# A recurrent layer with two networks: where the pieces of x lie in SBUF, relative to the weights

**Trace summary.** The page is one execution under the profiler, slowest core; times in us unless marked ns, Lnnn a source line. Parts: engine busy times, 40 slices in busy tenths (PEclk is TensorE's granted clock), DMA queues, the critical chain, the costliest instruction groups (busy, mean ns, idle before and its releaser), DMA issues.

```text
span 1055.6 us, 17238 instructions
## 1 busy us (share of the span) xinstructions
PE 1010.7 (96%) x5760; PEld 884.7 (84%) x5760; DVE 630.4 (60%) x1083; ACT 251.6 (24%) x500; POOL 493.3 (47%) x548
## 2 busy tenths in 40 slices
PE   4778989899999999999999999999999999999998
PEld 4678988888888888888888888888788888888887
DVE  8978798987776877687787777444331312121221
ACT  1233312222122121312122212323331212121211
POOL 7655586767574756565756757121020201011111
PEclk9789999999999999999999999999999999999999
DMA  6533212303111221204030310211301010101000
GB/s 198 161 94 105 77 54 68 93 30 117 34 65 57 85 65 43 76 1 137 11 108 12 117 33 4 90 45 47 118 1 60 1 60 9 51 15 45 22 7 30
DMA packets 36216, 64.56 MB, mean 61 GB/s; under 512 B 4928, under 2 KB 22720, under 8 KB 36160
## 3 DMA queue, kind: packets, MB, share of 16 engines
q1 hardware_dynamic: 30288, 52.12, 15.4%
q10 hardware_dynamic: 5872, 11.80, 3.8%
HBM read 54.46 MB, written 9.44 MB: 61 GB/s over the span
## 4 chain that ended last, share of the span: by engine, by line
PE 84%; DVE 6%; POOL 5%; issue 3%; ACT 1%; DMA 0%; SPq 0%; POOLq 0%; DVEq 0%
PE ps_sc L477 9%; PE ps_acc L459 8%; PE ps_acc L461 8%; PE ps_acc L460 8%; PE ps_gate L459 6%; PE ps_val L459 5%; PE ps_val L461 5%; PE ps_gate L460 5%; PE ps_gate L461 5%; PE ps_val L460 5%; PE ps_desk L500 4%; PE ps_sc L460 2%; PE ps_sc L459 2%; PE ps_sc L461 2%; POOL kT L1119 2%
## 5 line engine op out<-in xcount | busy, mean ns | idle before, releaser
L477 PE MATMUL ps_sc<-rB,kT 128*128 128x128 f32 x1152 | 161.5, 287 | 25.8 <-DVE A L900 12.4
L477 PEld LDWEIGHTS ps_sc<-rB,kT 128*128 128x128 f32 x1152 | 154.9, 200 | 37.2 <-DVE rB L877 19.6
L1119 POOL TENSOR_TENSOR kT<-kT,wT 128x256 f32<-128x256 f32 x168 | 142.9, 851 | 86.0 <-PE ps_sc L477 58.1
L1184 POOL TENSOR_TENSOR h_lo<-h2f,h_hi 128x512 fp32r<-128x512 f32 x36 | 46.4, 1290 | 253.6 <-ACT h_hi L822 253.6
L1091 POOL TENSOR_TENSOR h_lo<-act_h,h_hi 128x512 fp32r<-128x512 f32 (+1 forms) x83 | 98.1, 1182 | 109.5 <-ACT h_hi L676 104.4
L1124 POOL TENSOR_TENSOR rB<-rB,wT 64x256 f32<-64x256 f32 x144 | 120.0, 833 | 11.3
L877 DVE TENSOR_TENSOR rB<-rB,wT 64x256 f32<-64x256 f32 x144 | 96.5, 675 | 37.8 <-PE ps_sc L477 28.4
L459 PE MATMUL ps_gate<-x_hi,wg_hi 128*128 128x512 f32 (+1 forms) x252 | 97.4, 386 | 7.7 <-DVE act_h L853 5.8
L676 ACT ACTIVATE h_hi<-act_h 128x512 fp32r<-128x512 f32 (+1 forms) x84 | 48.0, 571 | 227.9 <-DVE act_h L856 227.6
L900 DVE COPY_PREDICATED A<-mask,ps_sc 128x512 f32<-128x512 uint8 x120 | 98.7, 822 | 0.0
L672 ACT ACTIVATE act_h<-ps_gate 128x512 f32<-128x512 f32 (+1 forms) x84 | 45.0, 536 | 217.7 <-PE ps_gate L461 217.6
(11 more groups left out here) (135 smaller groups left out, 2071.8 us busy)
## 6 DMA issues: line engine op xcount, KB each, us to landing
kT<-in_k_channels SPq DMA_DIRECT2D x24, 256.0 KB, 3.5
wT<-in_w_channels SPq DMA_DIRECT2D x24, 256.0 KB, 4.0
rB<-in_r_channels SPq DMA_DIRECT2D x48, 128.0 KB, 2.7
kL<-in_k_tokens SPq DMA_DIRECT2D x24, 192.0 KB, 2.4
rL<-in_r_tokens SPq DMA_DIRECT2D x24, 192.0 KB, 2.5
vL<-in_v_tokens SPq DMA_DIRECT2D x24, 192.0 KB, 2.4
x_scratch<-x1s SPq DMA_DIRECT2D x6, 768.0 KB, 4.3
xn<-x_scratch SPq DMA_DIRECT2D x6, 768.0 KB, 4.3
```

The source lines that it names most:

```text
L477: last = mm(ps_sc[:, j, q * T:(q + 1) * T], kT[2 * duo + j][:, q, :], rights, start=True, stop=True)
L1119: tt(half(kT[b][:, :, :], h, 0), half(kT[b][:, :, :], h, 0), block_decay(b, h, 1), ALU.mult).then_inc(k_scaled, 1)
```

**Old kernel.**

- time, median of 3 runs: 1058.18 us (1057.73 to 1061.74)
- span of the profiled execution, first to last instruction: 1055.6 us
- TensorE busy: 1010.7 us, 96% of the span
- TensorE's weight loads busy: 884.7 us, 84%
- VectorE, GpSimd, ScalarE busy: 630.4, 493.3, 251.6 us
- first network and recurrence: 0 to 750.9 us of the span
- second network: 750.9 us to the end

**Task.**

```python
# 1: a recurrence over 768 tokens (4 batches, 8 heads of 48), giving x, 3072 tokens x 384
state = w_t * state + outer(k_t, v_t);  y_t = r_t @ (state_before + outer(u * k_t, v_t))
# 2: the first network, d_ff = 1536
xn = x / rms(x) * rms_g
x = (silu(xn @ w_gate) * (xn @ w_val)) @ w_out
# 3: the second network, d_ff = 768
h = maximum(maximum(x @ w1, x @ w2), x @ w3)
return h @ w_out2
```

**Patch.** The small tensors gcol, ident and warm are asked for first, ahead of x_hi. They take 576 bytes, so x_hi to act_h move up by 576 bytes; all that comes behind them keeps its address. For the first network the distance of x against the weights becomes 0 (before: 112). In the second network x no longer uses x_hi and x_lo. Two rooms, each with a hi and a lo part of 1536 + 128 elements, are added behind ostage, at 79424 in the addresses above and in steps of 6656 bytes (13 x 512); tile i uses room i % 2, and starts X2_AT[i] elements into it. By these addresses the distance of x against w1, w2 and w3 is X2_AT[i]: 112, 0, 64, 4, 32 and 16 elements in tiles 0 to 5. The products with wo and wo2 keep distance 0. Since the place depends on the tile, the loops over the second network's tiles on PE, ACT and DVE are written out tile by tile; on SP and POOL they stay loops. No wait, transfer or operation is added or taken away.

```diff
--- before.py
+++ after.py
@@ -72,15 +72,15 @@
             return ctx.enter_context(nc.semaphore(name))
 
 
+        gcol = sb("gcol", [P, KC])
+        ident = sb("ident", [P, P])
+        warm = sb("warm", [P, 1])
         x_hi = sb("x_hi", [P, KC, TOK], F32R)
         x_lo = sb("x_lo", [P, KC, TOK], F32R)
         xn = sb("xn", [P, B, DM])
         xf = xn[:, :, :].rearrange("p b n -> p (b n)").rearrange("p (c t) -> p c t", t=TOK)
         x1s = sb("x1s", [P, KC, TOK])
         act_h = sb("act_h", [P, 2, TOK])
-        gcol = sb("gcol", [P, KC])
-        ident = sb("ident", [P, P])
-        warm = sb("warm", [P, 1])
 
         phase1 = ExitStack()
         p1 = lambda name, shape, dt=F32: sb(name, shape, dt, phase1)
@@ -129,7 +129,15 @@
         h2_hi = p2("h2_hi", [P, FC2, TOK], F32R)
         h2_lo = p2("h2_lo", [P, FC2, TOK], F32R)
         ostage = p2("ostage", [P, 2, DM])
+        x2_room = [[p2(f"x2_{s}{i}", [P, KC * TOK + P], F32R) for s in ("hi", "lo")] for i in range(2)]
         phase2.close()
+
+        X2_AT = (112, 0, 64, 4, 32, 16)
+
+        def x2_piece(i, lo):
+
+            room = x2_room[i % 2][lo]
+            return room[:, X2_AT[i]:X2_AT[i] + KC * TOK].rearrange("p (c t) -> p c t", t=TOK)
 
         ps_gate = psum("ps_gate", [P, TOK])
         ps_val = psum("ps_val", [P, TOK])
@@ -606,9 +614,9 @@
                     cols = slice(f * P, (f + 1) * P)
                     for n in range(3):
                         if f == 0:
-                            if isinstance(i, int) and i == 0:
+                            if i == 0:
                                 pe.wait_ge(wt2_lo, (n + 1) * KC)
-                        if isinstance(i, int) and i == 0 and f == 1 and n == 0:
+                        if i == 0 and f == 1 and n == 0:
                             pe.wait_ge(x1_copied, KC * PASSES)
 
                         after(pe, (m1_done, m2_done, m3_done)[n], i, FC2, f - 1)
@@ -617,9 +625,9 @@
                                 after(pe, x2_lo, i, KC, c + 1)
                             wt = w123[n]
                             last = split_products(bank3[f % 2][n], (wt[0][:, c, cols], wt[1][:, c, cols]),
-                                                  (x_hi[:, c, :], x_lo[:, c, :]), c == 0, c == KC - 1)
+                                                  (x2_piece(i, 0)[:, c, :], x2_piece(i, 1)[:, c, :]), c == 0, c == KC - 1)
                         last.then_inc(mm3_done[n], 1)
-                if isinstance(i, int) and i == 0:
+                if i == 0:
                     pe.wait_ge(wt2_lo, len(pieces2))
 
                 order = [(b, f) for b in range(B) for f in range(FC2)]
@@ -638,8 +646,7 @@
 
             pe.wait_ge(val_used, FC * PASSES)
             pe.wait_ge(u_taken, B * TILES)
-            phase2_tile(0)
-            with pe.Fori(1, TILES) as i:
+            for i in range(TILES):
                 phase2_tile(i)
 
 
@@ -740,7 +747,7 @@
                 else:
                     after(act, mm3_done[2], i, FC2, 0)
                 for c in range(KC):
-                    nc.scalar.activation(x_hi[:, c, :], xf[:, c, :], ACT.Copy).then_inc(x2_hi, 1)
+                    nc.scalar.activation(x2_piece(i, 0)[:, c, :], xf[:, c, :], ACT.Copy).then_inc(x2_hi, 1)
 
             def load_piece2(n):
                 _, last = loads_before(n)
@@ -821,10 +828,8 @@
                 after(act, out_full, i, B, 0)
                 nc.scalar.activation(h2_hi[:, f, :], h2f[:, f % 2, :], ACT.Copy).then_inc(h2_hi_done, 1)
 
-            phase2_tile(0)
-            with act.Fori(1, TILES - 1) as i:
-                phase2_tile(i)
-            phase2_tile(TILES - 1, last=True)
+            for i in range(TILES):
+                phase2_tile(i, last=i == TILES - 1)
 
 
         @block.vector
@@ -984,7 +989,7 @@
             def split_x2_lo(i):
                 for c in range(KC):
                     after(dve, x2_hi, i, KC, c + 1)
-                    tt(x_lo[:, c, :], xf[:, c, :], x_hi[:, c, :].bitcast(F32), ALU.subtract).then_inc(x2_lo, 1)
+                    tt(x2_piece(i, 1)[:, c, :], xf[:, c, :], x2_piece(i, 0)[:, c, :].bitcast(F32), ALU.subtract).then_inc(x2_lo, 1)
 
             def x_split_lo(n):
                 toks = tokens(n)[0]
@@ -1073,10 +1078,8 @@
                 if not last:
                     split_x2_lo(i + 1)
 
-            phase2_tile(0)
-            with dve.Fori(1, TILES - 1) as i:
-                phase2_tile(i)
-            phase2_tile(TILES - 1, last=True)
+            for i in range(TILES):
+                phase2_tile(i, last=i == TILES - 1)
 
 
         @block.gpsimd
```

**Outcome.** The kernel now needs 0.66% less time.

The changed kernel takes **1054.18 us** (median of 5 runs, 1053.40 to 1056.32), the kernel before 1061.74 us (5 runs, 1057.73 to 1062.74). The ratio is 0.9934, 95% interval 0.9915 to 0.9954: 0.7% faster. The forecast was 1051.7 us, a ratio of 0.9939 to the median known then.

What follows compares the result with a forecast made beforehand. TensorE was taken as the bound, busy 1010.7 of 1055.6 us. The terms -1.7 - 2.5 + 1.0 - 1.1 - 2.2, with two of 0, gave -6.5 us from the median of 1058.2: 1051.7 us, range 1046 to 1060.

Steps and rivals of the forecast that it cites:

- The forecast's own case: Whole kernel: x's distance to the weights sets matmul spacing, -6.5 us in sum, 1051.7 us; chance 0.36.
- Step 3: First network's 256-column passes, x at distance 0: 1.9 us more on PE, half hidden by waits, +1.0 us.
- Step 5: Second network, tiles 2 to 5 at 64, 4, 32 and 16: 230.0 ns per matmul, -2.2 us.
- Step 1: First network's last pass, x at distance 0: gate, val and w_out matmuls settle at 226.7 ns, -1.7 us.
- 2 four attention passes: Four passes beside the attention, x at distance 0: 96 gate and val parts 0.027 us shorter each, -2.5 us.
- 4 tile 1: Second network, tile 1 going to distance 0: 162 matmuls 6.7 ns shorter each, -1.1 us.
- 6 written-out loops: Second network's loops written out tile by tile: no change in time, 0 us.
- 7 transposes of xn: 72 transposes of xn, which moves by 64 bytes modulo 512: 0 taken, 0.5 us possible either way.
- The rival that the distance isn't the cause: Whole kernel: no address distance sets the matmul spacing, so the time stays at 1058.2 us; chance 0.17.
- A nearly free distance: Second network, tiles 2 to 5: 220 ns mean spacing, -8.6 us there, 1045.3 us in all; chance 0.13.
- the slower case: Second network, tiles 2 to 5: bad distances, 253.3 ns each, +13.0 us there, 1066.9 us in all; chance 0.12.
- The rival that only 0 is good: Second network, tiles 2 to 5: distances like 112 or up to 240 ns, 1054 to 1058 us; chance 0.22.

Runs made afterwards that it cites:

- own run: The kernel before with the second network's loops on PE, ACT and DVE written out and nothing moved: 0.9986 of the kernel before.
- the shifted weights: The changed kernel with w1, w2 and w3 moved up by 16 elements, x unmoved: tile 1 from 226.9 to 233.3 ns, tile 5 from 228.9 to 226.7.

**Why the prediction was right.**

The forecast's own case came in, and for its own reason in the steps that carry most of it; steps 3 and 5 came out near by luck. By its steps, from the profiles, behind the start:

| step | forecast | measured |
|---|---|---|
| 1 last pass | -1.7 us | 79.02 to 77.53: -1.5 |
| 2 four attention passes | -2.5 | 0.58 to 0.72 less each: -2.65 |
| 3 256-wide passes | +1.0 (both) | second pass 88.37 to 89.27: +0.9; the first lies in the start, not to be told |
| 4 tile 1 | -1.1 | -1.03 |
| 5 tiles 2 to 5 | -2.2 | -1.03, -0.27, 0, -0.71: -2.0 |
| 6 written-out loops | 0 | 0 (own run) |
| 7 transposes of xn | 0 | 12 of them 1.20 us from first to last start in both: 0 |
| sum | -6.5 | -6.3 |

**The row that carried it** was the w_out part of the last pass: two distances within one block, at the same width and clock. It gave 226.7 ns for distance 0, and tile 1 has 226.9, the settled spacing of all its later matmuls being 226.7. The gate part beside the attention was rightly read from its own kind and not from the settled one, which would have given 5.8 us: in the pass of those rows the 24 gate and val parts take 0.60 us less together (24 x 0.025), the w_out parts 0.07 less.

**Step 1** was 0.2 us too large. Most of the last pass's gate and val parts take 2.04 us as forecast, but two near its start take 2.10 and 2.19; there one matmul starts 0.29 us behind the one before, and no wait in the trace explains it.

**Step 3** had the sign right and the working wrong. I counted 0.04 us for each part and let the waits hide half. The second pass alone lost 0.90 us, which is close to its full share of 0.96 (24 parts x 0.04), but it wasn't lost in that way. The pass cut in two, at the start of its seventh part, in the kernel before and in the changed one:

```profile
126.72:140.00 13.28, 12.38 (x100) 11.70 (x101) 11.49 (x21) 3.59 (x11) 11.43 (x14) 1.00 0.08 23
140.00:215.09 75.09, 66.89 (x570) 65.06 (x568) 67.61 (x135) 16.90 (x45) 54.28 (x67) 1.00 0.27 82
```

```profile
129.87:144.02 14.15, 12.53 (x101) 11.77 (x101) 11.57 (x21) 3.58 (x11) 12.24 (x14) 1.00 0.07 22
144.02:219.14 75.12, 67.23 (x569) 65.60 (x568) 67.75 (x135) 16.90 (x45) 53.67 (x66) 1.00 0.25 81
```

The first six parts lose 0.87 us, of which only 0.15 is busy time of PE; the rest is idle, 1.62 us in place of 0.90. In this stretch VectorE waits 0.8 us for GpSimd's rB where it waited 0.3, and PE stands idle 1.3 us ahead of the scores' matmuls where it stood 0.6. The other 30 parts make PE busy 0.34 us longer and the stretch only 0.03 longer: there the waits hide nearly all. So a changed wait made the 0.9, and that it is near 24 x 0.04 is chance. The distance is still its cause: the first six parts take 13.3 us in the four runs with distance 112 and 14.2 us in the ten with 0. Why so small a shift changes the waits so much isn't shown. The first pass can't be told from the start: it takes 70.7 to 72.0 us in the four and 70.4 to 73.1 us in the ten.

**Step 5** was right in sum by luck: I took 230.0 for each, and they are 226.9, 231.6, 233.3 and 228.9, mean 230.2. No row could tell them apart.

The rival that the distance isn't the cause fell at tiles 0 and 1 and for good with the shifted weights. The Trainium skill, "TensorE: Matmul & The Clock Gate", "Part 2: What happens when you issue a matmul", says that the two read ports are independent and that loading the next weights takes no bandwidth from the running matmul. What the prediction drew from this, that no distance matters, doesn't agree with these traces: the same matmuls take 226.7 to 236.5 ns by the distance alone. Whether it is bandwidth that the load takes, no run here shows. A nearly free distance wasn't found at this load: none of 24 tiles at 19 distances was under 226.7 ns. The bad ones reach 236.5, far from the 248 at which the slower case would have begun. The rival that only 0 is good was the nearest: of the four new distances only 64, which proved to be the same as 0, is as good, and 32 equals 112.

What the forecast didn't weigh is the start. (The 2.6 us that it put around the span is too much as well: the profiled run of the changed kernel took 1054.25 us with a span of 1052.5. It fell out of the forecast, which is the old median less 6.5 us.) The two profiled spans differ by 3.1 us, not 6.5, and the two comparisons of the same two kernels gave 0.9934 and 0.9952. Both intervals hold 0.994, which is 6.3 us of 1060.

**Open.** Why the distance acts as it does: that spacings of triples come out at 680 and 700 ns again and again (226.7 and 233.3 each), that half the load prefers another distance, that one distance (96) gave 232.4 ns in one run and 233.3 in another, and that 256 columns turn the sign, is measured and not explained. No run took the load away altogether, or changed its speed.

**What to carry to other kernels.**

Where TensorE is the bound and F32R weights are reloaded for every matmul, read the spacing of starts in settled stretches, product by product, and compare it with the columns at the granted clock; two products of one width with different spacings point at their addresses. Moving three small tensors, so that x and the weights stood a multiple of 512 bytes apart, gave 0.9% here for three lines; 256 bytes did as well in the tile that had it. Which distance is best depends on the width of the stream and the size of the load (0 and 64 elements at 512 columns, 112 rather than 0 at 256, 4 with half the weight columns), so measure it at the shape in use, all products of a sequence together, one tile per distance as this change does: six are read from one run. And where an engine also waits, don't add up what the parts lose: look where in the stretch the loss arises. In the second 256-wide pass nearly all of it came from a changed wait in the first six parts.

**What the runs showed of the hardware that I had not expected.**

- The spacing of 128 x 128 by 512 F32R matmuls repeats with the distance every 256 bytes (eight pairs alike to 0.1 ns).
- Less to load can cost more: with 64 weight columns in place of 128 the spacing at distance 0 rose from 226.9 to 230.0 ns.
- One of three products at another distance can bring a sequence from 226.7 to 233.3 ns, as much as if all three stood there (x_hi at 0, x_lo at 32).
- The spacing's dependence on the distance turns its sign with the width: 0 rather than 112 gains 6.6 ns at 512 columns (226.7 and 233.3) and costs 6.7 ns at 256 (120.0 and 113.3).
- The start varies by some us between executions: the first transposes of xn begin at 59.5 us in one of the changed kernel and at 61.5 us in another; in the kernel before at 55.2.
